# The products of the value memory with the first layer's weights: plain fp32 replaced by split fp32r in three passes

## The edit

An item's two plain fp32 products, each on 64 columns of the value memory, become three-pass split products. The value memory is kept as a hi and a lo part, each padded with zeros to full 128-column blocks for the two pairs of heads; both blocks accumulate into one PSUM tile, so an item is six fp32r matmuls of 128x128 weights by 512 columns. The weights of the item (two 128x512 slices) are split too: ScalarE rounds the slice of the item after next into one of two buffers behind each item's own copy, and GpSimd subtracts. VectorE makes the lo part of the value memory. A wait ahead of the second layer's weight rounding is dropped. Sizes of everything else, loads and stores stay.

```diff
+        ws_hi = [place(f"ws_hi{i}", [2, BANK], F32R, i * WS) for i in range(2)]
+        ws_lo = [place(f"ws_lo{i}", [2, BANK], F32R, (2 + i) * WS) for i in range(2)]
...
-        vT = place("vT", [2, P], F32, at)
+        vT_hi = place("vT_hi", [2, 2, P], F32R, at)
+        vT_lo = place("vT_lo", [2, 2, P], F32R, at + 4 * P * 4)
...
+        def vT_blocks(a, gi):
+
+            return a[:, gi].rearrange("p r (q c) -> p (r q) c", q=2)[:, 0:4:3]
...
-                cols = slice(n // 2 * BANK, (n // 2 + 1) * BANK)
-                if isinstance(i, int) and i < NI:
-                    pe.wait_ge(w1_in_loaded[n // 2], 16)
-                pe.wait_ge(vT_made, g + 1)
+                pe.wait_ge(ws_lo_made, i + 1)
+                pe.wait_ge(vT_lo_made, g + 1)
                 if beyond(turn - 1):
                     pe.wait_ge(turn_over, turn - 1)
-
                 for p in range(2):
-                    lm = slice(p * 2 * M, (p + 1) * 2 * M)
-                    mm = nc.tensor.matmul(hid(at, BANK)[lm], vT[:, gi, lm], w_in_raw[:, 2 * gi + p, cols], start=True, stop=True)
+                    mm = three_passes(hid(at, BANK), vT_hi[:, gi, p], vT_lo[:, gi, p],
+                                      ws_hi[gi][:, p], ws_lo[gi][:, p], p == 0, p == 1)
...
-                    nc.scalar.copy(vT[:, slot % 2], t.ps_vT).then_inc(vT_made, 1)
+                    nc.scalar.copy(vT_blocks(vT_hi, slot % 2), t.ps_vT).then_inc(vT_hi_made, 1)
...
-            def item(i, n, at):
+            def split_hi(i, n):
+
+                if not isinstance(i, int) or i >= 2:
+                    act.wait_ge(item_done, i - 1)
+                if isinstance(i, int) and i < NI:
+                    act.wait_ge(w1_in_loaded[n // 2], 16)
+                gi, cols = n % 2, slice(n // 2 * BANK, (n // 2 + 1) * BANK)
+                nc.scalar.copy(ws_hi[gi][:], w_in_raw[:, 2 * gi:2 * gi + 2, cols]).then_inc(ws_hi_made, 1)
+
+            def item(i, n, at, split=True):
                 act.wait_ge(item_done, i + 1)
                 nc.scalar.copy(w1_hi[n // 2][:, n % 2], hid(at, BANK)).then_inc(w1_hi_made, 1)
+                if split:
+                    split_hi(i + 2, (n + 2) % NI)
...
-                if f == 0:
-                    act.wait_ge(ones_made, GROUPS + 1)
...
+                        item(item_index(u, parity, n), n, at + 1, split=attend)
...
+                if stage == S_KMT:
+                    split_hi(0, 0)
+                    split_hi(1, 1)
...
+                elif stage == S_KMT:
+                    dve.wait_ge(vT_hi_made, g + 1)
+                    nc.vector.tensor_tensor(vT_blocks(vT_lo, slot % 2), t.ps_vT,
+                                            vT_blocks(vT_hi, slot % 2).bitcast(F32), ALU.subtract).then_inc(vT_lo_made, 1)
...
+            def split_lo(i, n):
+
+                pool.wait_ge(ws_hi_made, i + 1)
+                gi, cols = n % 2, slice(n // 2 * BANK, (n // 2 + 1) * BANK)
+                nc.gpsimd.tensor_tensor(ws_lo[gi][:], w_in_raw[:, 2 * gi:2 * gi + 2, cols], ws_hi[gi][:].bitcast(F32),
+                                        ALU.subtract).then_inc(ws_lo_made, 1)
...
+                    if n is not None and attend:
+                        split_lo(item_index(u, parity, n) + 2, (n + 2) % NI)
...
+            for a in (vT_hi, vT_lo):
+                nc.gpsimd.memset(a[:].bitcast(F32), 0.0).then_inc(zeros_ready, 1)
+            for i in range(4):
+                split_lo(i, i)
...
             ones(2, A)
+            for i in range(4, 6):
+                split_lo(i, i)
             half(0, 0, True)
```

More of the change, by code:

```diff
@@ L163, in build @@
         w2_in_loaded = [sem(f"w2_in_loaded{i}") for i in range(4)]
+        ws_hi_made, ws_lo_made = sem("ws_hi_made"), sem("ws_lo_made")
         w_out_hi_made, w_out_ready = sem("w_out_hi_made"), sem("w_out_ready")
@@ L169, in build @@
         kv_done, kvT_done, kmT_copied = sem("kv_done"), sem("kvT_done"), sem("kmT_copied")
-        vT_made = sem("vT_made")
+        vT_hi_made, vT_lo_made = sem("vT_hi_made"), sem("vT_lo_made")
         kv_copied_act, kv_copied_dve = sem("kv_copied_act"), sem("kv_copied_dve")
@@ L206, in build @@
             t.ps_kmT = ps[:, t.bank + 1, 0:P]
-            t.ps_vT = ps[:, t.bank + 1, P:2 * P]
+            t.ps_vT = ps[:, t.bank + 1, P:2 * P].rearrange("p (q c) -> p q c", q=2)
             t.ps_halves = ps[:, t.bank:t.bank + 2, 0:HALF]
@@ L272, in turns @@
             return made
-        ZEROS = 3
+        ZEROS = 5
         TURNS1 = STEPS1 + ITEMS
@@ L538, in half @@
                     if n is not None:
-                        item(item_index(u, parity, n), n, at + 1)
+                        item(item_index(u, parity, n), n, at + 1, split=attend)
                     if attend:
```

## What the kernel has to compute

```python
a = exp(phi - max(phi)); a = a / (sum(a) + 1e-9)                # per head, 32 memory slots
k_m = einsum('bhsm,bhsd->bhmd', a, k)
v_m = einsum('bhsm,bhsd->bhmd', a, v)
scores = scale * matmul(q, k_m.transpose(0, 1, 3, 2))
attn = exp(scores - max(scores)); attn = attn / (sum(attn) + 1e-9)
x = matmul(attn, v_m)                     # (8, 8, 576, 64) -> (4608, 512)
h = x @ moe_w_in;  g = where(h > 0, h, exp(min(h, 0)) - 1);  x = g @ moe_w_out
h = x @ moe2_w_in; g = h * clip(h + 3, 0, 6) / 6;            out = g @ moe2_w_out
```

## The kernel as it stood

| quantity | value |
|---|---|
| median of 3 runs | 1644.4 us (1643.49 to 1644.68) |
| profiled execution: its time, its span | 1644.68 us, 1643.0 us |
| mean granted TensorE clock | 0.996 |
| busy in the span: PE, DVE, ACT, POOL | 1583.4, 663.8, 659.1, 132.2 us |
| 0 to 90 us (prologue, first steps): PE, ACT, POOL busy | 62.34, 38.73, 18.55 us |
| 90 to 700 us (first layer with items): PE, ACT, POOL busy | 584.46, 323.95, 25.32 us of 610 |
| 780 to 1640 us (second layer): PE busy | 859.28 us of 860 |
| the items' matmuls (line 359) | 256 records, median 629 ns |

### Profiler output for the unedited kernel

How to read it: one execution, slowest core, us unless ns; L and a number is a source line. 1 busy time by engine, 2 the same in 40 slices (tenths; PEclk the granted TensorE clock), 3 DMA queues, 4 the chain that set the end, 5 groups by cost and what they waited for, 6 DMA issues and landing times.

```text
span 1643.0 us, 25173 instructions
## 1 busy us (share of the span) xinstructions
PE 1583.4 (96%) x9680; PEld 1354.1 (82%) x9680; DVE 663.8 (40%) x1179; ACT 659.1 (40%) x1379; POOL 132.2 (8%) x99
## 2 busy tenths in 40 slices
PE   5899999999999999999999999999999999999999
PEld 3687988879888798887998888888888888888887
DVE  3555555555555555555443223232222232323222
ACT  2555555545555455555573222222222222222222
POOL 0320000000000000000082101010101010101000
PEclk9899999999999999999999999999999999999999
DMA  9422221222212222120421010101010101010000
GB/s 243 128 51 51 66 58 37 51 53 66 58 34 55 53 66 53 32 62 2 146 89 67 0 52 0 52 0 51 0 51 0 51 0 51 0 42 9 3 22 26
DMA packets 178100, 79.48 MB, mean 48 GB/s; under 512 B 152400, under 2 KB 160592, under 8 KB 178000
## 3 DMA queue, kind: packets, MB, share of 16 engines
q1 hardware_dynamic: 168528, 76.07, 17.5%
q10 hardware_dynamic: 9472, 2.07, 0.9%
HBM read 59.24 MB, written 18.87 MB: 48 GB/s over the span
## 4 chain that ended last, share of the span: by engine, by line
PE 57%; issue 36%; DVE 2%; ACT 2%; POOL 1%; ACTq 1%; POOLq 0%; DVEq 0%
PE ps L283 18%; PE ps L285 18%; PE ps L284 18%; POOL rows L737 1%; PE ps L359 1%; DVE g L653 1%; PE ps L304 1%; ACT g_hi L513 0%; ACTq L566 0%; ACT g L511 0%; DVE g_lo L655 0%; PE ps L322 0%; ACT g L509 0%; ACTq L564 0%; PE ps L331 0%
## 5 line engine op out<-in xcount | busy, mean ns | idle before, releaser
L283 PE MATMUL ps<-g_hi,w_out_lo 128*128 128x288 f32 x1024 | 316.0, 309 | 0.9 <-POOL w_out_lo L726 0.6
L284 PE MATMUL ps<-g_lo,w_out_hi 128*128 128x288 f32 x1024 | 302.3, 295 | 1.7 <-issue 1.7
L285 PE MATMUL ps<-g_hi,w_out_hi 128*128 128x288 f32 x1024 | 302.0, 295 | 0.0
L519 ACT ACTIVATE g<-ps,one_half 128x512 f32<-128x512 f32 x144 | 99.3, 690 | 465.6 <-PE ps L285 465.6
L661 DVE SCALAR_TENSOR_TENSOR g<-g,ps 128x512 f32<-128x512 f32 x144 | 99.2, 689 | 450.5 <-ACT g L519 450.5
L283 PE MATMUL ps<-x_hi,w_in_lo 128*128 128x512 f32 x576 | 224.1, 389 | 0.0
L284 PE MATMUL ps<-x_lo,w_in_hi 128*128 128x512 f32 x576 | 224.1, 389 | 0.0
L285 PE MATMUL ps<-x_hi,w_in_hi 128*128 128x512 f32 x576 | 224.1, 389 | 0.0
L283 PE MATMUL ps<-w_out_hi,g_lo 128*128 128x512 f32 x576 | 224.1, 389 | 0.0
L284 PE MATMUL ps<-w_out_lo,g_hi 128*128 128x512 f32 x576 | 224.1, 389 | 0.0
L285 PE MATMUL ps<-w_out_hi,g_hi 128*128 128x512 f32 x576 | 224.1, 389 | 0.0
(11 more groups left out here) (116 smaller groups left out, 1953.9 us busy)
## 6 DMA issues: line engine op xcount, KB each, us to landing
layer_out<-y_sb SPq DMA_DIRECT2D x16, 576.0 KB, 3.1
x_raw<-layer_out SPq DMA_DIRECT2D x9, 1024.0 KB, 7.0
kv<-in_k SPq DMA_DIRECT2D x60, 144.0 KB, 3.4
kv<-in_v SPq DMA_DIRECT2D x60, 144.0 KB, 3.4
q<-in_q SPq DMA_DIRECT2D x60, 144.0 KB, 2.9
w_in_raw<-in_moe_w_in SPq DMA_DIRECT2D x8, 1024.0 KB, 10.9
w_out_raw<-in_moe_w_out SPq DMA_DIRECT2D x8, 1024.0 KB, 6.1
out<-out_sb SPq DMA_DIRECT2D x8, 1024.0 KB, 5.1
```

What stands on the lines that cost most here:

```text
L283: nc.tensor.matmul(dst, a_lo, b_hi, start=first, stop=False)
L284: nc.tensor.matmul(dst, a_hi, b_lo, start=False, stop=False)
L285: return nc.tensor.matmul(dst, a_hi, b_hi, start=False, stop=last)
L519: nc.scalar.activation(g2[f % 2][:], hid(f, BLOCK), ACT.Relu, bias=one_half[:, 0:1], scale=1.0 / 6.0).then_inc(e_made, 1)
```

## On the chip

Slower: a run takes 1.2% more time than it did.

The changed kernel took 1662.93 us (median of 4 runs, 1662.77 to 1663.4) against 1643.95 us before, a ratio of 1.0125 with a 95% interval of 1.0111 to 1.0137: about 19 us slower. The four runs of the kernel before lay between 1638.73 and 1644.68 us, so the growth is well clear of their spread. The profiled spans are 1661.2 and 1643.0 us.

What follows compares the result with a forecast made beforehand. TensorE was taken to set the pace, busy 584 of 610 us between 90 and 700 us. Sum: 1644.4 + 13 (items) - 3 (hidden in waits) + 5 (prologue) + 2 (attention steps, first unit) = 1661.4, so 1661 us; range 1651 to 1672.

Steps and rivals of the forecast that it cites:

- main term: First layer's 64 weight items on TensorE: six passes each lengthen its path, 24 x 0.08 + 40 x 0.28 = 13 us.
- The size per item: Six 512-column passes at 0.214 us, 1.28 us; +0.08 us in 3 of 8 items, +0.28 in 5 with fp32 behind.
- What hides in waits: On TensorE's path, perhaps 3 us of the 13 us growth hides in waits it already has.
- In steady state both splits fit: ScalarE cast about 1.2 us, GpSimd subtraction 2.5 us: both fit in the 6 us before an item's buffers are next used.
- later attention steps and the first unit together: Later attention steps and GpSimd's load in the first unit may add 2 us.
- The prologue: ScalarE makes two slices ahead of query copies and two ahead of scores copies; TensorE waits 2 x 2.4, about 5 us.
- the 26 us of idle TensorE: Counter-case: TensorE's idle time from 90 to 700 us and prologue waits swallow the change, about 1645 us; chance not slower: faster 0.05, within 0.2% 0.06.
- A rival cause: Posed with the experiments: ScalarE and GpSimd work and its waits carry most loss; without weight splits 1645 to 1652 us; no chance given.

## Afterwards

### Why the prediction was right, and where its terms were off

The forecast of 1661 us, with 1651 to 1672, held: 1662.93 us were measured. The mechanism of its main term, longer items on TensorE's path, is confirmed. The sum around it came out near partly by luck: several terms were off and made up for each other.

- **The main cause is TensorE's longer items, as predicted.** An item went from two plain fp32 products that run side by side, 64 columns each, about 1.20 us, to six full-width passes, one behind the other, 1.39 us with ordinary work behind it. With the six passes alone (no splits of weights from the seventh item on, no remainder of the value memory) the kernel took 1655.4 us against 1644.0 before: 11.4 of the 19 us. In a pair of units inside the loop (eight items) the passes account for 1.63 of 2.36 us.
- **The size per item.** The prediction took 0.214 us per pass and added a 0.10 us gap before an fp32 step, +0.08 us for three items in eight and +0.28 for five. The trace has 0.23 us per pass and no gap. The pitch was mis-sized because 860 us were divided by all matmuls of a stretch that begins inside the first layer, where passes have 288 columns and come every 0.13 us. The transpose starts one ordinary pitch behind the last pass (0.24 us). In a pair inside the loop, with the passes alone, the three items with ordinary work behind grew by 0.16 to 0.17 us each and the five with an fp32 step behind by 0.15 to 0.26, together 1.61 us. For 64 items that makes 13 us, the 13 us forecast: the two errors cancel.
- **What hides in waits.** The prediction took 3 us off for waits that TensorE already has. Inside the loop nothing hides: the items grew by 1.61 us in a pair and the pair by 1.63. At the end of the loop's body something does: the kernel before has a stop of 0.61 us and one of 1.08 behind the item there, given only as "issue", and with six-pass items both are gone. In all the steady part grew by 9.9 us with the passes alone where seven times 1.63 make 11.4, so about 1.5 us hid, half of what was taken off.
- **"In steady state both splits fit" failed.** The prediction gave the splits no cost there because they fit in the 6 us between an item and the next use of its buffers. They do fit: from 110 to 800 us the profile shows no wait of TensorE for a split slice. But they take room elsewhere. The 1.06 us cast stands in ScalarE's queue ahead of the next hidden block, and GpSimd's 2.4 us subtraction stretches a VectorE instruction from 0.46 to 1.01 us; together 0.40 us per pair, of which leaving out the subtraction alone gives back 0.21 and leaving out the cast too the other 0.19. With plain short items the same splits cost 0.60 us per pair (102.78 against 102.18).
- **The remainder of the value memory was not priced at all.** It puts a VectorE instruction between ScalarE's copy and the query transposes, 0.33 to 0.34 us per pair, measured with and without the long items. The prediction had 2 us for later attention steps and the first unit together. In the steady part alone the splits of the weight slices took 2.2 us (749.5 less 747.4 us without them) and the remainder another 2.0 (747.4 less 745.3 us).
- **The prologue was over-priced.** Two stops of TensorE, 2.4 us each, were forecast, because ScalarE casts slices ahead of the query copies and of the scores copies. In the changed kernel ScalarE, then TensorE:

```profile
28.73 1.99 ACT L501 CAST ws_hi<-w_in_raw 128x1024 fp32r<-128x1024 f32 x2
...
30.62 0.39 ACT L483 COPY qT<-ps 128x288 f32<-128x288 f32 x1
...
31.07 0.93 PEld L330 LDWEIGHTS ps<-ident,q 96*128 96x128 f32 x6 [0.89 <-ACT qT L483]
31.07 1.22 PE L330 MATMUL ps<-ident,q 96*128 96x96 f32 x6 [0.60 <-ACT qT L483]
```

  The casts begin while the first transposes still run, so TensorE stands 0.60 us, once. The first hidden product came 2.6 us later in all. How much of that is the items' own length can't be told: the kernels that share this prologue reached that product between 50.5 and 52.4 us, with a granted clock of 0.77 to 1.00 from 20 to 35 us. The first pair of units behind it has a cost of its own: from the first hidden product to the key/value step near 116 to 120 us the kernel before took 65.9 us, the three that split no slices from the seventh item on 64.6 to 65.8, and the four that still cast them 66.6 to 68.9; the granted clock from 50 to 90 us was 0.90 to 0.94 in all of them. Together the growth ahead of the steady part is 4.1 us, where 5 for the prologue and a share of the 2 us had been allowed.
- **That the 26 us of idle TensorE would swallow the change** (about 1645 us, the outcome the prediction held against its own) did not happen: inside the loop the passes' growth came through in full, and only the two stops at the loop's end took some of it in.
- **A rival cause, that the splits' work on ScalarE and GpSimd carries most of the loss,** is refuted by the same runs: with 58 of 64 slices not split the kernel still took 1658.0 us. The work is not free, though: with plain items and all the splits the kernel took 1653.6 us, 10.8 us above before, the prologue and the value memory's remainder included. In the whole change it costs less, because a long item on TensorE hides part of ScalarE's lateness: the splits lengthen TensorE's wait for the readout ahead of an item by 2.2 us in all with plain items (2.4 to 4.6 us) and by 1.0 with six-pass items (1.3 to 2.3). With four passes per item only 15.6 of the expected 29.4 us came back, and that wait grew from 2.3 to 7.8 us.
- **Not tried:** split passes on 64 columns each. Whether these would also run side by side, no run shows.

### What to carry to other kernels

Before replacing a plain fp32 product by a split one, look at how its records start: two narrow products that start together already share the array, and here three full-width passes for each, run in turn, cost more than they did (1.39 against 1.20 us). Take a pitch from neighbouring starts of the same shape, not from a window's average, which may mix shapes. Where several steps follow the changed one, measure the growth behind each kind: one of them does not stand for all. And price helper work not only by when its result is due: also by the queue it stands in, and by what runs on VectorE while GpSimd reads SBUF.

### What the runs showed of the hardware

- A VectorE subtraction with both inputs in SBUF took 0.46 us alone and 1.01 us when it began during a 2.4 us GpSimd subtraction; leaving GpSimd's work out brought 0.46 us back in the same place.
- Two plain fp32 products of 512 columns on 64 array columns each ran as two pairs of records and let the next product start 1.01 us after the first; six fp32r passes at full width take 1.38 us.
- An fp32 transpose step behind a 512-column pass starts after that pass's ordinary pitch, 0.24 us; behind a 288-column pass (pitch 0.13) an fp32 item starts after 0.22 us. In these rows the delay at the change of type adds to the short pass only.
- At the end of the loop's body TensorE stands still without a wait that the profile names. A pair of units across it took 104.2 to 106.8 us in these kernels, one inside the loop 101.8 to 104.4 us.
